# Router product from a transposed copy of the weights, earlier preparation in the first unit, and earlier reading of the tile plan

### Which function is being tuned?

```python
# q, k, v, a_re, a_im: (4, 8, 768, 48)
mag = sqrt(a_re**2 + a_im**2)
scale = minimum(mag, 0.999) / (mag + 1e-6)
ar, ai = a_re * scale, a_im * scale
for t in range(768):
    S_re, S_im = ar*S_re - ai*S_im + k[t] (x) v[t], ar*S_im + ai*S_re
    y[t] = q[t] @ S_re
x = y as (3072, 384)

h = x @ w_in                                   # (384, 2048)
g = (a0 + a1*h + a2*h**2 + a3*h**3) / (1 + |b0|*|h| + |b1|*h**2 + 1e-6)
x = g @ w_out                                  # (2048, 384)

en = emb / (norm(emb) + 1e-6)                  # (8, 384)
logits = (x / (norm(x) + 1e-6)) @ en.T / tau
e = argmax(logits); gate = softmax(logits)[e]
out = gate * (relu(x @ w1[e]) @ w2[e])         # w1 (8, 384, 1024), w2 (8, 1024, 384)
```

### What was edited?

A second copy of w_out, transposed on the host, is an input. It is loaded into the half of `ST` that unit 1 will use later, behind the first decay values and four small constants and ahead of the queries, keys and values. TensorE makes all 16 blocks of the router's columns from it, with no transposes, before unit 0, and one ScalarE copy takes them all; `wout_en` leaves unit 0. The normalization of the expert embeddings, which stood after `prepare(0, 0)`, now stands in the middle of it on ScalarE and VectorE.

In unit 0 alone `ahead` is 2: the steps of `prepare(0, 1)` that belong to slots 0 and 1 come before the loop, and slot j takes those of slot j + 2.

In the second mixture TensorE reads the two numbers of the plan at the top of a tile's round and not between the transposes and the second product. The loads of the second block of first weights, and of later experts' second weights, wait until the first tile of rows has landed.

```diff
@@ build
-        woT = [mt[:, n, 0:DM].rearrange("p (k t) -> p k t", k=KT) for n in range(2)]
+        woT = ST[:, 1, 0:KT * F].rearrange("p (k f) -> p k f", k=KT)
@@ sync
             load_decay(0, 0)
-            load_qk(0, 0)
-            load_v(0, 0)
             sp.dma_start(emb_sb[:, :], emb).then_inc(s_ld, 16)
...
+            sp.dma_start(woT, w_out_t.rearrange("(k p) f -> p k f", p=128)).then_inc(s_wt, 16)
+            load_qk(0, 0)
+            load_v(0, 0)
             sp.dma_start(wout_sb[:, :, 0:DM], w_out.rearrange("(f p) n -> p f n", p=128)).then_inc(s_wo, 16)
...
             sp.sem_inc(s_w2, NW2)
+            sp.wait_ge(s_xg, 16)
             for e in range(NW2, E):
@@ scalar and vector: unit
+                ahead = 0 if ffn else AHEAD
+                other.until(spot(ahead, BEFORE_A) - 1)
                 for j in range(NP):
-                    other.until(spot(j, BEFORE_A))
+                    other.until(spot(j + ahead, BEFORE_A))
                     if att:
                         attention(b, h, 2 * j)
-                    other.until(spot(j, AFTER_A))
+                    other.until(spot(j + ahead, AFTER_A))
...
-                    if not ffn:
-                        wout_en(2 * j)
-                        wout_en(2 * j + 1)
-                if not ffn:
-                    wout_en(NF)
@@ scalar
-            Alongside(prepare(0, 0)).until(spot(NP, 0))
+            first = Alongside(prepare(0, 0))
+            first.until(spot(1, AFTER_G))
             act.wait_ge(s_ld, 64)
...
             tables(LOG_EXP)
+            first.until(spot(NP, 0))
+            act.wait_ge(s_we, 1)
+            f(wout_sb[:, :, DM:DM + E], PB[:, B_H[0], 0:NF * E].rearrange("p (f e) -> p f e", e=E),
+              ACT.Copy).then_inc(s_wn, 1)
             units(act, unit, last_ffn)
...
             load_rows(0)
+            act.wait_ge(s_xg, 16)
             load_first(1, 1)
@@ vector
-            Alongside(prepare(0, 0)).until(spot(NP, 0))
+            first = Alongside(prepare(0, 0))
+            first.until(spot(2, BEFORE_A))
             dve.wait_ge(s_ld, 64)
...
             V.tensor_copy(enT[:, :, :], PB[:, B_T, 0:KT * E].rearrange("p (k e) -> p k e", k=KT)).then_inc(s_set, 1)
+            first.until(spot(NP, 0))
@@ tensor
-            def wout_en(t):
...
+            def wout_en():
+
+                pe.wait_ge(s_set, 8)
+                pe.wait_ge(s_wt, 16)
+                for i in range(NF):
                     for k in range(KT):
-                        ins = mm(PB[:, B_H[1], 0:E], woT[(t - 1) % 2][:, k, :], enT[:, k, :],
+                        ins = mm(PB[:, B_H[0], i * E:(i + 1) * E], woT[:, k, i * 128:(i + 1) * 128], enT[:, k, :],
                                  start=(k == 0), stop=(k == KT - 1))
...
+            wout_en()
             units(pe, unit, last_ffn)
...
                 for h in range(2):
                         j = i * 2 + h
+                        e = planned(pe, 1, j, E - 1)
+                        slot = planned(pe, 2, j, NW2 - 1)
                         pe.wait_ge(s_tc, j + 1)
...
                         rows_t()
-                        e = planned(pe, 1, j, E - 1)
-                        slot = planned(pe, 2, j, NW2 - 1)
                         pe.wait_ge(s_w2, e + 1)
```

More of the change, by code:

```diff
@@ L3, with build @@
 from contextlib import ExitStack
-def build(nc, re_t, im_t, q_t, k_t, v_t, v_n, w_in, w_out, ca, cb, emb, tau, w1, w2, out, xs, y_t):
+def build(nc, re_t, im_t, q_t, k_t, v_t, v_n, w_in, w_out, w_out_t, ca, cb, emb, tau, w1, w2, out, xs, y_t):
     fp32 = mybir.dt.float32
@@ L49, in build @@
     RANK = 7
+    AHEAD = 2
     PI = 3.14159265358979
@@ L212, in build @@
         s_sq = sem("square_sums")
-        s_wt = sem("wout_T_ready")
-        s_wc = sem("wout_T_copied")
+        s_wt = sem("wout_T_loaded")
         s_we = sem("wout_en_ready")
@@ L724, in unit @@
                         front(u - 1, j)
-                    other.until(spot(j, AFTER_F))
+                    other.until(spot(j + ahead, AFTER_F))
                     if att and 2 * j + 1 < STEPS:
                         attention(b, h, 2 * j + 1)
-                    other.until(spot(j, AFTER_B))
+                    other.until(spot(j + ahead, AFTER_B))
                     if ffn:
                         back(u - 1, j)
-                    other.until(spot(j, AFTER_G))
-                    if not ffn:
-                        wout_en(2 * j)
-                        wout_en(2 * j + 1)
-                if not ffn:
-                    wout_en(NF)
+                    other.until(spot(j + ahead, AFTER_G))
                 if att:
@@ L746, in unit @@
                         load_second(act, e, s_w2a)
[L748 to L754, removed]
             def last_ffn():
@@ L1398, in unit @@
                 if isinstance(u, int) and u == 1:
-                    pe.wait_ge(s_wn, NF)
+                    pe.wait_ge(s_wn, 1)
+                    pe.wait_ge(s_wo, 16)
                     pe.wait_ge(s_win, 16)
                 for j in range(NP):
-                    if isinstance(u, int) and u == 0 and j == 0:
-                        pe.wait_ge(s_set, 8)
                     if att and j == 0:
@@ L1437, in last_ffn @@
                 ranks(NU - 1)
-            def wout_en(t):
[L1441 to L1447, removed]
+            def wout_en():
+                pe.wait_ge(s_set, 8)
+                pe.wait_ge(s_wt, 16)
+                for i in range(NF):
                     for k in range(KT):
-                        ins = mm(PB[:, B_H[1], 0:E], woT[(t - 1) % 2][:, k, :], enT[:, k, :],
+                        ins = mm(PB[:, B_H[0], i * E:(i + 1) * E], woT[:, k, i * 128:(i + 1) * 128], enT[:, k, :],
                                  start=(k == 0), stop=(k == KT - 1))
[L1451 to L1455, removed]
+                ins.then_inc(s_we, 1)
             pe.wait_ge(s_cst, 13)
@@ L1499, in _ @@
                         ins.then_inc(s_ey, 1)
-_INS = ["re_t", "im_t", "q_t", "k_t", "v_t", "v_n", "w_in", "w_out", "ca", "cb", "emb", "tau", "w1", "w2"]
+_INS = ["re_t", "im_t", "q_t", "k_t", "v_t", "v_n", "w_in", "w_out", "w_out_t", "ca", "cb", "emb", "tau", "w1", "w2"]
 def kernel(**inputs):
@@ L1519 @@
         "v_n": np.ascontiguousarray(x["v"].transpose(0, 2, 1, 3)).reshape(B, S, H * D),
-        "w_in": x["moe_w_in"], "w_out": x["moe_w_out"], "ca": x["moe_a"], "cb": x["moe_b"],
+        "w_in": x["moe_w_in"], "w_out": x["moe_w_out"], "w_out_t": x["moe_w_out"].T, "ca": x["moe_a"], "cb": x["moe_b"],
         "emb": x["moe2_expert_emb"], "tau": x["moe2_tau"].reshape(1), "w1": x["moe2_w1"], "w2": x["moe2_w2"],
```

### What does the profiler show before the change?

How to read it: one execution, slowest core, us unless ns; L and a number is a source line. 1 busy time by engine, 2 the same in 40 slices (tenths; PEclk the granted TensorE clock), 3 DMA queues, 4 the chain that set the end, 5 groups by cost and what they waited for, 6 DMA issues and landing times.

```text
span 1235.6 us, 15766 instructions
## 1 busy us (share of the span) xinstructions
PE 1077.7 (87%) x5282; PEld 778.4 (63%) x5283; DVE 639.1 (52%) x1084; ACT 555.6 (45%) x754; POOL 161.7 (13%) x112
## 2 busy tenths in 40 slices
PE   0079799999999799999999999988098999999996
PEld 0078766667667466667567676544076777777775
DVE  4735359789789578779689745454201111111111
ACT  4443367687587377587587454554110001001000
POOL 3212002012112011112112000000000000000000
PEclk9999989999999989999899999999599999999999
DMA  9431601511701701701700700300656554554553
GB/s 300 93 81 39 135 1 39 97 39 40 154 1 39 156 1 39 149 6 39 154 1 1 169 31 1 122 1 19 214 200 223 186 178 144 188 178 144 188 178 121
DMA packets 61780, 126.22 MB, mean 102 GB/s; under 512 B 4867, under 2 KB 47508, under 8 KB 61328
## 3 DMA queue, kind: packets, MB, share of 16 engines
q1 hardware_dynamic: 37472, 55.94, 20.4%
q10 hardware_dynamic: 20912, 60.00, 14.2%
q0 software_dynamic: 3328, 9.47, 2.0%
HBM read 95.40 MB, written 11.83 MB: 87 GB/s over the span
## 4 chain that ended last, share of the span: by engine, by line
PE 63%; DVE 19%; issue 7%; ACT 6%; DMA 3%; SPq 1%; DVEq 0%; ACTq 0%; POOL 0%; POOLq 0%
PE PB L1362 16%; PE PB L1497 12%; PE PB L1484 12%; PE PB L1375 10%; PE PB L1281 3%; PE PB L1302 3%; DVE mw L1067 3%; PE PB L1317 2%; DVE mt L1068 2%; DVE ST L860 2%; PE PB L1313 2%; ACT mt L580 2%; PE PB L1449 2%; PE PB L1332 1%; DVE mt L1070 1%
## 5 line engine op out<-in xcount | busy, mean ns | idle before, releaser
L1362 PE MATMUL PB<-xT,win_sb 128*128 128x384 f32 x768 | 274.2, 509 | 13.8 <-DVE mt L1070 13.7
L1375 PE MATMUL PB<-wout_sb,g_sb 128*128 128x392 f32 x768 | 270.0, 502 | 4.6 <-DVE g_sb L1078 4.6
L1362 PEld LDWEIGHTS PB<-xT,win_sb 128*128 128x128 f32 x768 | 147.2, 198 | 111.0 <-DVE mt L1070 17.8
L1375 PEld LDWEIGHTS PB<-wout_sb,g_sb 128*128 128x128 f32 x768 | 144.8, 194 | 101.9 <-DVE g_sb L1078 6.1
L1497 PE MATMUL PB<-ST,tmp 128*128 x448 | 151.8, 492 | 15.3 <-issue 15.3
L1484 PEld LDWEIGHTS PB<-im_sb,win_sb 128*128 128x128 f32 x1344 | 156.1, 194 | 8.3 <-issue 1.1
L1484 PE MATMUL PB<-im_sb,win_sb 128*128 128x128 f32 x1344 | 156.3, 277 | 0.8 <-ACT im_sb L580 0.8
L1497 PEld LDWEIGHTS PB<-ST,tmp 128*128 128x128 f32 x448 | 82.8, 190 | 73.8 <-issue 21.8
L1067 DVE SCALAR_TENSOR_TENSOR mw<-mw,coef,PB 128x768 f32<-128x768 f32 x64 | 64.5, 1008 | 106.9 <-ACT mt L580 106.9
L580 ACT ACTIVATE tmp<-PB 128x512 f32<-128x512 f32 x28 | 16.7, 597 | 225.3 <-PE PB L1484 225.3
L580 ACT ACTIVATE mw<-PB,coef 128x768 f32<-128x768 f32 x64 | 57.5, 898 | 118.0 <-PE PB L1362 117.7
(11 more groups left out here) (168 smaller groups left out, 1320.1 us busy)
## 6 DMA issues: line engine op xcount, KB each, us to landing
win_sb<-w ACTq DMA_DIRECT2D x30, 1536.0 KB, 6.3
ST<-tmp SPq DMA_DIRECT2D x48, 193.5 KB, 5.1
ST<-tmp SPq DMA_DIRECT2D x48, 192.0 KB, 7.9
ST<-w ACTq DMA_DIRECT2D x4, 1536.0 KB, 9.5
ST<-w SPq DMA_DIRECT2D x4, 1536.0 KB, 9.5
re_sb<-xs ACTq DMA_DIRECT2D x29, 193.0 KB, 2.6
re_sb<-re_t SPq DMA_DIRECT2D x8, 576.0 KB, 5.2
im_sb<-im_t SPq DMA_DIRECT2D x8, 576.0 KB, 7.0
```

Source lines behind the costliest of these rows:

```text
L1362: ins = mm(PB[:, B_H[i % 2], 0:BLK], win_sb[:, k, i * 128:(i + 1) * 128], xT[:, h, k, :], start=(k == 0), stop=(k == KT - 1))
L1375: ins = mm(PB[:, B_X2[t], 0:DM + E], g_sb[:, i % NG, t * 128:(t + 1) * 128], wout_sb[:, i, :], start=(i == 0), stop=(i == NF - 1))
```

### What were the times without the change?

| What | us |
|---|---|
| Median of 3 runs (lowest, highest) | 1240.47 (1239.83, 1243.27) |
| The profiled execution | 1237.57 |
| Its span | 1235.6 |
| Busy: PE, PEld | 1077.7 (87%), 778.4 (63%) |
| Busy: DVE, ACT, POOL | 639.1 (52%), 555.6 (45%), 161.7 (13%) |
| PE busy in 0 to 31, 31 to 62, 62 to 93, 93 to 124, 124 to 155 us | 0.00, 0.45, 23.49, 28.49, 24.60 |
| PE busy in 155 to 186, 186 to 217 us | 30.21, 31.00 |
| PE busy in 853 to 884, 884 to 930, 930 to 980, 980 to 1235 us | 10.86, 32.15, 44.82, 237.13 |

### Faster or slower?

Change in run time: -3.8%.

The median fell from 1240.15 us (4 runs of before beside it, 1237.37 to 1243.27) to 1192.92 us (4 runs, 1191.01 to 1195.54): ratio 0.9623, 95% interval 0.9603 to 0.9642, 47 us. The spans of the two profiled executions, 1235.6 and 1189.2 us, differ by 46.4 us, so the traces hold nearly all of it.

A forecast was written before the change was run, and what follows sets the result against it. The prediction took unit 0 as a serial exchange between TensorE and its helpers, and TensorE as the bound of nearly every later unit. It summed 1240.5 - 31 - 9 - 3 = 1197.5 us, predicting 1198 us, range 1185 to 1214.

The forecast's parts named there:

- the opening: Up to unit 1: moving the router's product ahead of unit 0, with preparation's head start, gives 31 us.
- the rounds: Second mixture, 28 rounds: reading the plan early hides most of the 15.3 us issue time before the second product, 9 us.
- the first loads: First load of rows, 9.05 us on the chain against a median of 2.6: 3 us of the 6.5 come off.
- the 37 us: Unit 0: the router's 16 blocks would be 43 us, of which 37 us were taken as really on the chain.
- interleaving: Unit 0: interleaving with the next unit's preparation and stacking should take back about 4 us of the opening's gain.
- the embeddings: First preparation: normalization of the embeddings, now inside it, delays the start by about 2 us.
- The 3 MB of transposed weights: Opening: these weights fall in time before the queries are needed.
- The claim that TensorE's saved time stays saved: After the opening: TensorE is the bound of nearly every unit, so what is saved early stays saved.

### Why was the prediction right, and where it was off?

The forecast was 1198 us (1185 to 1214) and the measured time 1192.92 us, 47 us below before. Direction and range held; the sum was made of 31 us for the opening, 9 us for the rounds and 3 us for the first loads, 43 us together. All three were mis-sized where it counts, in opposite directions: in the traces the opening gave 26.3 us and the rounds 16.9, and the 3 us of the first loads did not last to the end. That the sum came so close is in part luck.

**The main cause.** Two parts make the time. (1) The router's product left unit 0: the exchange of 16 blocks between TensorE and ScalarE was the chain that ended it, and with the product moved ahead but no head start for preparation, unit 1 started at 132.75 us where it had started at 153.69; with the head start, at 127.40 us. That is 26.3 us, and it is still there when the plan begins (848.48 against 874.98 us). (2) The read of the plan moved in TensorE's instruction stream: with the read put back between the transposes and the second product, the kernel took 1214.22 us, 21.3 us more than 1192.92. That kernel is still 25.9 us below before, which fits the opening's part.

**The opening, forecast 31 us, measured 26.3.** The forecast subtracted from unit 0's 86.9 us the 37 us that the exchange held on the chain, and gave back 4 us for interleaving and 2 us for the embeddings. The step that failed is the 4 us. Unit 0 lasted 60.2 us where 86.9 - 37 leaves 49.9, so 10.3 us came back and not 4. The 37 us were nearer: in the chain before, the pieces of the exchange add up to about 34 us (products 18.7, ScalarE's copies 5.4, transposes about 10). Taking the exchange off let the next chain come out: VectorE's steps of the next unit's preparation, with attention's mask behind them from 73.82 to 94.29 us. With the head start taken away unit 1 started 5.35 us later and the time rose by 6.9 us to 1199.81 us. With it added to the kernel before, where the exchange still ended unit 0, unit 1 started 3.7 us earlier, but the time was 1239.30 us against 1240.15, no measurable change. With 16 scans (7 us of VectorE) left out of that preparation, unit 1 started only 3.3 us earlier, since VectorE then waited 3.6 us for attention's products: VectorE's steps do hold unit 0, and attention's own chain comes 3.3 us behind them. The traces show a part of the excess: two VectorE operations that overlapped a GpSimd operation took 2.69 us where the same one takes 0.55, and 2.53 us where it takes 0.75, together 3.9 us.

**The embeddings, forecast 2 us, measured 0.3 at the start of unit 0** (67.17 against 66.83 us). The inserted steps did cost VectorE time, 21.36 to 24.87 us on the chain, but part of it was time in which it waited for ScalarE, and the first decay values were in by 8.12 us and not 8.92. The 3 MB of transposed weights delayed nothing on the chain, as forecast.

**The rounds, forecast 9 us, measured 16.9 in the traces and 21.3 by the run that undid it.** The mechanism was right and the size too careful: I expected most of the 15.3 us of stall to be hidden, 9 us, and all of it was; only ahead of the very first product is there 1.8 us of issue time. What I missed is the second part: the second product holds the chain for 5.42 us behind a stall and for 5.16 us without one, 0.26 us in each of 28 rounds, 7.3 us. Together 22.6 us were to be had. The trace's 16.9 is less by three items: a first product of 8.49 us (granted clock 0.76 in the first 13 us) where before it took 7.27 us (0.86), 2.7 us more of waiting for rows (4.7 against 2.0 us), and one second product of 6.87 us in a stretch at a clock of 0.89.

**The order of the loads, forecast 3 us, measured 3.0 at the first product and nothing in the end.** With both waits for the first rows removed the kernel took 1192.81 us, against 1192.92. The first load of rows took 4.20 us with the waits, 7.16 without them, but the rounds behind took 322.15 us with them and 318.8 without them. The forecast counted the earlier start and not what the first rounds take back: in the two traces 0.7 us in the first product, 0.9 us in waits for rows, and 1.7 us in the one slow second product. That the postponed weight loads cause all of this is not shown, with one trace of each.

**The claim that TensorE's saved time stays saved** held: the stretch from unit 1 to the plan took 721.3 us before and 721.1 after, and 719.8 to 723.1 us in the traces of the other kernels.

### What carries over to other kernels?

Before a serial exchange is taken off a chain, find the chain that lies next under it, here the next unit's preparation on VectorE, and price the change by the distance between the two: with about 34 us of exchange taken off, and no head start, unit 0 became 22.0 us shorter (64.9 us against 86.9). A head start that changed nothing in the time with the first chain in place (1239.30 us) was worth 6.9 us once it was gone. An idle gap of "issue" ahead of an engine's instruction can be work of its sequencer, here two reads of the plan; putting them behind a long run of queued instructions hid them. Count also the overlap that the engine loses at such a gap. An earlier start of a stage should be followed to the stage's end before it is counted.

### What did the runs show of the hardware that was not expected?

- The restart: the second product (8 products, 16 matmul instructions of 384 columns) took 5.42 us of the chain behind a gap of 0.34 us or more and 5.16 us without one, at the granted clock of 1.00 in both. Of the 0.26 us, 0.16 are overlap with the transposes ahead of it and 0.10 the first instruction (585 ns against 486).
- A small VectorE operation became up to six times as long beside GpSimd. In the timeline of the kernel after, the normalization of the embeddings (8 x 384) took 2.42 us where it took 406 ns before, and ended 0.2 us after a GpSimd operation; the multiplication of the state and a `tensor_scalar` of unit 0 ended 0.4 and 0.6 us after theirs (start us, us, engine, line):

```profile
20.77 3.06 POOL L506 TENSOR_TENSOR ST<-ST 128x1152 f32<-128x1152 f32 x1 [4.56 <-DVE ST L849]
...
21.63 2.42 DVE L1208 TENSOR_SCALAR emb_sb<-emb_sb,esm 8x384 f32<-8x384 f32 x1
...
85.49 2.61 POOL L506 TENSOR_TENSOR q_sb<-q_sb,ST 128x1152 f32<-128x1152 f32 x1 [3.58 <-DVE ST L855]
85.83 2.69 DVE L1055 TENSOR_TENSOR state<-stmp,ST 96x384 f32<-96x384 f32 x1
...
88.06 5.62 POOL L506 TENSOR_TENSOR k_sb<-k_sb,ST 128x1152 f32<-128x1152 f32 x1
...
88.44 2.82 DVE L889 TENSOR_TENSOR_SCAN ST<-ST,carry 128x384 f32<-128x384 f32 x3
91.18 0.66 DVE L1042 TENSOR_TENSOR at_sb<-PB,causal 128x512 f32<-128x512 f32 x1
91.77 2.53 DVE L896 TENSOR_SCALAR ST<-ST 128x1152 f32<-128x1152 f32 x1
```

  The Trainium skill, in "SBUF — State Buffer", section "Who interferes with whom", says that VectorE and GpSimd share a pair of ports, that only some VectorE instructions need it, and that whoever issues first holds it for the whole instruction while the other is fully blocked. This trace agrees: all three VectorE operations started inside a GpSimd operation and ended just behind its end. Not every one is held: in the last GpSimd operation three scans and a mask, which reads PSUM, took their usual time (2.82 and 0.66 us), and it was GpSimd's operation that lasted 5.62 us, where the same one took 2.63 us before. No run here moved one of them to show it by itself.
- Moving the same read of the plan in the instruction stream, with no change in what it reads or how long it takes (about 0.3 us for each load), changed the whole kernel by 21.3 us.
